# One K load per tile with a matmul for the memory keys, and a new order of routing, weights and halves in an attention-MoE-MLP kernel

**Profile.** The page is one execution under the profiler, slowest core; times in us unless marked ns, Lnnn a source line. Parts: engine busy times, 40 slices in busy tenths (PEclk is TensorE's granted clock), DMA queues, the critical chain, the costliest instruction groups (busy, mean ns, idle before and its releaser), DMA issues.

```text
span 1056.3 us, 16496 instructions
## 1 busy us (share of the span) xinstructions
PE 988.2 (94%) x5904; PEld 809.6 (77%) x5905; DVE 466.1 (44%) x844; ACT 259.3 (25%) x405; POOL 175.5 (17%) x122
## 2 busy tenths in 40 slices
PE   5988677999999999996899999999999999999995
PEld 4877555788888888885688888888888888888884
DVE  5765564422222322224754545454454545445442
ACT  2433331222222222222122223222222222222220
POOL 3022225600064640003700100010010001001001
PEclk9999878999999999999999999999999999999998
DMA  7999837411143341111201101010110101001001
GB/s 258 334 339 322 295 102 218 163 49 40 40 129 120 98 141 40 42 68 52 88 1 40 40 1 41 1 40 1 41 40 0 40 0 40 0 0 40 1 1 40
DMA packets 29773, 88.26 MB, mean 84 GB/s; under 512 B 4512, under 2 KB 4512, under 8 KB 29728
## 3 DMA queue, kind: packets, MB, share of 16 engines
q1 hardware_dynamic: 16432, 49.27, 14.0%
q0 software_dynamic: 8736, 31.49, 8.7%
q10 hardware_dynamic: 4560, 6.88, 1.7%
HBM read 66.08 MB, written 21.54 MB: 83 GB/s over the span
## 4 chain that ended last, share of the span: by engine, by line
PE 83%; DMA 6%; DVE 5%; SPq 2%; issue 2%; ACT 2%; POOL 1%; ACTq 0%; DVEq 0%; POOLq 0%
PE duo L759 8%; PE duo L760 8%; PE duo L761 8%; PE duo L639 4%; PE duo L640 4%; PE duo L641 4%; PE solo L655 4%; PE solo L657 4%; PE solo L656 4%; PE solo L767 4%; PE duo L769 4%; PE duo L767 4%; PE duo L768 4%; PE solo L769 4%; PE solo L768 4%; DMA W_plain<-in_qk 3%
## 5 line engine op out<-in xcount | busy, mean ns | idle before, releaser
L759 PE MATMUL duo<-mem_r,W 128*128 128x512 f32 x384 | 154.4, 402 | 6.3 <-DVE mem L1258 6.3
L760 PE MATMUL duo<-mem_r,W 128*128 128x512 f32 x384 | 152.3, 397 | 0.0
L761 PE MATMUL duo<-mem_r,W 128*128 128x512 f32 x384 | 151.6, 395 | 0.0
L928 ACT ACTIVATE mem<-mem 128x512 f32<-128x512 f32 x96 | 60.7, 632 | 292.6 <-DVE mem L1253 292.6
L1253 DVE TENSOR_SCALAR mem<-duo 128x512 f32<-128x512 f32 x96 | 66.4, 691 | 132.2 <-PE duo L761 131.5
L510 POOL DMA_INDIRECT out<-staging,mem x24 | 23.4, 974 | 503.6 <-DVE staging L1244 499.0
L1260 DVE TENSOR_TENSOR mem_r<-mem,mem_r 128x512 fp32r<-128x512 f32 x96 | 69.0, 719 | 66.9 <-ACT mem_r L930 66.9
L639 PE MATMUL duo<-W,mem_r 128*128 (+1 forms) x208 | 86.9, 418 | 5.9 <-DVE mem_r L1092 3.5
L930 ACT ACTIVATE mem_r<-mem 128x512 fp32r<-128x512 f32 x96 | 60.6, 632 | 127.9 <-DVE mem L1258 127.9
L759 PEld LDWEIGHTS duo<-mem_r,W 128*128 128x128 f32 x384 | 72.7, 189 | 24.1 <-issue 7.9
L842 ACT ACTIVATE mem<-duo 128x512 f32<-128x512 f32 x52 | 31.1, 598 | 234.2 <-PE duo L641 234.2
(11 more groups left out here) (185 smaller groups left out, 1559.9 us busy)
## 6 DMA issues: line engine op xcount, KB each, us to landing
W_plain<-in_qk SPq DMA_DIRECT2D x48, 384.0 KB, 5.5
W_plain<-in_v SPq DMA_DIRECT2D x48, 260.0 KB, 4.9
staging<-in_moe_w POOLq DMA_DIRECT2D x8, 1024.0 KB, 6.9
mem<-xs SPq DMA_DIRECT2D x27, 257.0 KB, 2.7
ys<-mem ACTq DMA_DIRECT2D x26, 256.5 KB, 3.7
mem<-ys SPq DMA_DIRECT2D x6, 1026.0 KB, 5.4
staging<-in_moe_w_in POOLq DMA_DIRECT2D x4, 1024.0 KB, 6.5
staging<-in_moe_w_out POOLq DMA_DIRECT2D x4, 1024.0 KB, 6.3
```

The lines of the kernel that those rows point to most:

```text
L759: nc.tensor.matmul(psA[f % 2], w_in_at(0, kk, f), gxh[j][:, kk, :], start=(kk == 0), stop=False)
L760: nc.tensor.matmul(psA[f % 2], w_in_at(0, kk, f), gxl[j][:, kk, :], start=False, stop=False)
L761: done = nc.tensor.matmul(psA[f % 2], w_in_at(1, kk, f), gxh[j][:, kk, :], start=False, stop=(kk == KD - 1))
```

**Starting point.**

| what | value |
|---|---|
| time, median of 3 (lowest to highest) | 1063.08 us (1061.63 to 1064.17) |
| the profiled execution: time, span | 1058.07 us, 1056.3 us |
| TensorE busy | 988.2 us, 94% of the span |
| VectorE, ScalarE, GpSimd busy | 44%, 25%, 17% |
| DMA moved | 88.26 MB |
| chain that ended last: TensorE, DMA, VectorE | 83%, 6%, 5% |
| loads of q and K | 48 of 384.0 KB |
| loads of V | 48 of 260.0 KB |
| loads of expert weights into `staging` | 8 of 1024.0 KB |

**Reference program.**

```python
# attention: 4 batches, 8 heads, 768 tokens, head size 64; chunks of 32 queries
for c in range(24):
    k_ctx = k[:, :, max(0, 32*c - 16):min(768, 32*c + 40)]     # a window of 56 keys
    k_full = concatenate([mem_k, k_ctx], axis=2)               # and 8 memory keys
    a = softmax(q_c @ k_full.T / 8)
    out[:, :, chunk] = a @ v_full
x = out as (3072, 512)
# MoE: 8 experts, top 1
e_idx = argmax(x @ w_gate + modality_bias[modality_id])
x[mask_e] = gate_w * (relu(x[mask_e] @ w1[e]) @ w2[e])         # 512 -> 1024 -> 512
# MLP
return elu(x @ w_in) @ w_out                                   # 512 -> 2048 -> 512
```

**Patch.** K of a tile is loaded once (152 keys with the halo, then the 8 memory keys) in place of four windows of 64; the scores of a chunk read 56 of these columns, and one matmul for each pair of heads, with all 128 queries as weights, makes the scores of the memory keys. The routing of the last batch goes ahead of the first items on every engine. The first expert's W2 is loaded by SyncE behind the rows of the first items, not by GpSimd. The expert of rank r is put in half r%2, not (r+1)%2, and the wait ahead of `w_in` is changed with it. The tags of a tile's rows, and the ids that go with `y`, are copied by ScalarE, not VectorE.

```diff
-K_COLS = PAIRS * CPT * KEYS
+TILE_KEYS = P + HALO
+K_ROW = TILE_KEYS + MEM
+K_COLS = PAIRS * K_ROW
...
+        def keys_of(g, at, n):
+            return qk_in[g % NBUF].rearrange("p (h c) -> p h c", h=2)[:, :, at:at + n]
         def k_of(g, r, c):
-            at = KEYS * (CPT * r + c)
-            return qk_in[g % NBUF].rearrange("p (h c) -> p h c", h=2)[:, :, at:at + KEYS]
+            return keys_of(g, K_ROW * r + CHUNK * c, WIN)
+        def mem_k_of(g, r):
+            return keys_of(g, K_ROW * r + TILE_KEYS, MEM)
...
         def first_w_at(n):
-            return RANK + HALF * (2 * (n // PIECES)) + PIECE * (n % PIECES)
+            return HALF * (2 * (n // PIECES)) + PIECE * (n % PIECES)
...
 # SyncE, behind the loads of rows[0] and rows[1]
+            for n in range(PIECES):
+                sp.dma_start(*w2_piece(w2, first_raw(PIECES + n), e, n)).then_inc(first_staged[PIECES + n], 16)
...
 # GpSimd, ahead of scatter(BATCH - 1)
-            pool.wait_ge(first_known, 2)
-            e = pool.value_load(first_expert[0:1, 0:1], min_val=0, max_val=E - 1)
-            for n in range(PIECES):
-                pool.dma_start(*w2_piece(w2, first_raw(PIECES + n), e, n)).then_inc(first_staged[PIECES + n], 16)
...
 # GpSimd, split(r)
-                    at = ((r + 1) % 2) * RANK + HALF * (2 * (n // PIECES)) + PIECE * (n % PIECES)
+                    at = (r % 2) * RANK + HALF * (2 * (n // PIECES)) + PIECE * (n % PIECES)
...
 # GpSimd, ahead of the splits of w_in
-            end = pool.value_load(rank_end[0:1, bass.ds(ranks - ranks % 2, 1)], min_val=0, max_val=N_ITEMS)
+            end = pool.value_load(rank_end[0:1, bass.ds(ranks - 1 + ranks % 2, 1)], min_val=0, max_val=N_ITEMS)
             wait_alone(pool, layer2_done, end + 1, pool_seen)
...
 # TensorE, score(g)
                 for r in range(PAIRS):
+                    pair = scores[g % 2][:, 2 * r:2 * r + 2, :]
                     for c in range(CPT):
-                        done = nc.tensor.matmul(psS[g % 2][CHUNK * c:CHUNK * c + CHUNK, 2 * KEYS * r:2 * KEYS * r + 2 * KEYS],
-                                                q_of(g, r, c), k_of(g, r, c), start=True, stop=True)
+                        nc.tensor.matmul(pair[CHUNK * c:CHUNK * c + CHUNK, :, 0:WIN], q_of(g, r, c), k_of(g, r, c), start=True, stop=True)
+                    at = K_COLS + P * r
+                    done = nc.tensor.matmul(pair[:, :, WIN:KEYS], qk_in[g % NBUF][:, at:at + P], mem_k_of(g, r), start=True, stop=True)
...
             def offset_of(rank):
-                return ((rank + 1) % 2) * RANK
+                return (rank % 2) * RANK
...
 # TensorE, behind attention
+            ranks_in(BATCH - 1)
             turn_rows(0, 0, 0)
+            count(BATCH - 1)
             pe.wait_ge(xh_ready, 1)
             pe.wait_ge(xl_ready, 1)
-            layer1(0, RANK, 0, by_piece=True)
-            ranks_in(BATCH - 1)
-            layer1(0, RANK, 1)
+            layer1(0, 0, 0, by_piece=True)
+            layer1(0, 0, 1)
             turn_rows(1, 1, 0)
-            count(BATCH - 1)
...
 # ScalarE
             def high_x(i, j):
                 act.wait_ge(rows_turned, i + 1)
                 nc.scalar.activation(xh[j].rearrange("p k s -> p (k s)"), psX[:, :], ACT.Copy).then_inc(xh_ready, 1)
+                nc.scalar.activation(tags[:, bass.ds(2 * i, 2)], rows[j][:, D:ROW], ACT.Copy).then_inc(tags_ready, 1)
...
                 act.wait_ge(y_ready, i + 2)
+                nc.scalar.activation(y[:, D:D + 1], tags[:, bass.ds(2 * i + 1, 1)], ACT.Copy).then_inc(id_ready, 1)
...
             high_w(0)
+            weigh(BATCH - 1)
+            high_w(1)
             high_x(0, 0)
-            high_w(1)
-            weigh(BATCH - 1)
...
 # VectorE: the copies of tags and ids go, and the order is
+            take_logits(BATCH - 1)
+            choose(BATCH - 1)
+            tag(BATCH - 1)
+            take_ranks(BATCH - 1)
+            place(BATCH - 1)
             low_w(0)
             low_x(0, 0)
             low_w(1)
-            take_logits(BATCH - 1)
-            choose(BATCH - 1)
-            tag(BATCH - 1)
-            low_w(2)
-            take_ranks(BATCH - 1)
-            place(BATCH - 1)
-            low_x(1, 1)
-            low_w(3)
...
 # VectorE: low_x(1, 1) ahead of the tables of item rows; behind them low_w(2), low_w(3), low_h(0)
...
-        program(nc, args, out, dram, mem, mem_r, parts[0], (parts[2], parts[4]), W, staging)
+        program(nc, args, out, dram, mem, mem_r, parts[4], (parts[1], parts[3]), W, staging)
```

More of the change, by code:

```diff
@@ L697, in _ @@
             pe.wait_ge(h_ready, 1)
-            layer1(1, RANK, 0)
+            layer1(1, 0, 0)
             turn_h(0, 0)
-            layer1(1, RANK, 1)
+            layer1(1, 0, 1)
             layer2(0, 0, 0)
@@ L1093, in low_x @@
                                         xh[j].rearrange("p k s -> p (k s)").bitcast(F32), ALU.subtract).then_inc(xl_ready, 1)
-                nc.vector.tensor_copy(tags[:, bass.ds(2 * i, 2)], rows[j][:, D:ROW]).then_inc(tags_ready, 1)
             def low_h(i):
@@ L1109, in take_y @@
                 nc.vector.tensor_scalar(y[:, 0:D], psY[j][:, :], tags[:, bass.ds(2 * i, 1)], None, ALU.mult).then_inc(y_ready, 1)
-                nc.vector.tensor_copy(y[:, D:D + 1], tags[:, bass.ds(2 * i + 1, 1)]).then_inc(id_ready, 1)
+            take_logits(BATCH - 1)
[3 more added lines that the diff above has]
+            place(BATCH - 1)
             low_w(0)
@@ L1136, in _ @@
             nc.vector.tensor_scalar(live[:, 0:1], end_rest[:, E - 1:E], tiles_first, None, ALU.add).then_inc(live_known, 1)
-            low_h(0)
             c.link(nc.vector.tensor_tensor(end_e, end_rest, not_first, ALU.mult))
@@ L1149, in over_ranks @@
                 return r.unsqueeze(1).to_broadcast([1, E, E])
+            low_x(1, 1)
             c.link(nc.vector.tensor_tensor(passed, over_items(end_e), item_id, ALU.is_le))
@@ L1159, in _ @@
             nc.vector.tensor_tensor(item_row, it_sum, at_live, ALU.add).then_inc(rows_known, 1)
+            low_w(2)
+            low_w(3)
+            low_h(0)
             c.link(nc.vector.tensor_scalar(used, tiles_e, 1.0, None, ALU.min))
@@ L1284, in build @@
         with ExitStack() as plain:
-            parts = [plain.enter_context(nc.sbuf_tensor(f"W_plain{n}", [P, cols], F32)) for n, cols in enumerate((RANK, HALF, HALF, HALF, HALF))]
+            parts = [plain.enter_context(nc.sbuf_tensor(f"W_plain{n}", [P, cols], F32)) for n, cols in enumerate((HALF, HALF, HALF, HALF, RANK))]
             mem = plain.enter_context(nc.sbuf_tensor("mem", [P, MEM_COLS], F32))
@@ L1300, in _laid_out @@
     q_t = q.reshape(BATCH, PAIRS, 2, TPB, P, HD).transpose(0, 3, 2, 5, 1, 4).reshape(N_TILES, 2, HD, Q_COLS)
-    k_w = np.stack([np.concatenate([k_pad[:, :, CHUNK * n:CHUNK * n + WIN], mem_k], axis=2) for n in range(n_chunks)], axis=2)
-    k_w = k_w.reshape(BATCH, PAIRS, 2, TPB, CPT, KEYS, HD).transpose(0, 3, 2, 6, 1, 4, 5).reshape(N_TILES, 2, HD, K_COLS)
+    k_w = np.stack([np.concatenate([k_pad[:, :, P * t:P * t + TILE_KEYS], mem_k], axis=2) for t in range(TPB)], axis=2)
+    k_w = k_w.reshape(BATCH, PAIRS, 2, TPB, K_ROW, HD).transpose(0, 3, 2, 5, 1, 4).reshape(N_TILES, 2, HD, K_COLS)
     qk = np.stack([np.concatenate([k_w[:, 0], q_t[:, 0]], axis=2), np.concatenate([q_t[:, 1], k_w[:, 1]], axis=2)], axis=1)
```

**Predicted.** Two places were to decide: attention with the routing behind it, and the hand-over from the experts to the last MLP. The sum was 1063 - 2 (front) + 29 (hand-over) = 1090 us, range 1077 to 1101.

**After the run.** New time over old: 1.0263, so slower.

| what | before | after |
|---|---|---|
| time, median (lowest to highest), timed together | 1062.88 us (1061.63 to 1064.17) | 1090.19 us (1088.69 to 1094.33) |
| ratio, 95% interval | 1 | 1.0263 [1.0232, 1.0294] |
| the profiled execution: time, span | 1058.07 us, 1056.3 us | 1088.69 us, 1087.1 us |
| TensorE busy | 988.2 us | 1017.1 us |
| load of q and K | 384.0 KB, 5.5 us | 288.0 KB, 4.3 us |

The account below looks back on a forecast made before the run.

Parts of the forecast that it names:

- The main cause it named: Hand-over from experts to last MLP: rank 2 sits in w_in's half, so w_in starts at about 491.9 us and w_out queues behind.
- The pause: Last MLP: after three up steps TensorE stands until the first w_out piece at about 530 us; 28 us lost.
- the clock: Last MLP: perhaps 1 to 3 us more lost if TensorE's clock falls in the pause.
- The forecast of the first down step: Last MLP: the first w_out piece, done at 498.4 us before, would be done at about 530.
- The front: Attention with the routing behind it, as a whole: about -2 us, between -8 and +5.
- Attention: Attention stage: about +0.7 us a tile, 16 over 24 tiles, less at most 9.6 from K waits; net about +7.
- The K waits: Attention: smaller K traffic can return at most the 9.6 us that scores waited for K.
- The step that failed: Attention scores: four 128-wide matmuls a tile cost 0.79 us like the gate's, narrower windows return 0.11; about +0.7 a tile.
- The order behind attention: Behind attention: the 9.8 us wait for the first rows swallows attention's loss; last batch's routing and pads move into it.
- The rival: Memory matmuls hide behind windows, front gains nearly 9.6 + 11.5 us, pause shrinks to 20: about 1062; not slower: 0.04 plus 0.03.

**Why the prediction was right, and where three of its terms were wrong.**

The prediction said 1090 us, 27 us slower; the change took 1090.19 against 1062.88. The main cause it named is shown: three experts are in use, rank 2 is the last, and with rank r in half r%2 it sits in the half that `w_in` takes. GpSimd's splits of `w_in` start at 499.89 us, not at 350.89, and `w_out` queues behind them, so that TensorE waits 6.8 us for the first piece of `w_in` and, three up steps later, 19.6 us for the first of `w_out`. With that placing (the parity) alone added to the kernel before, the time rose by 23.6 us (ratio 1.0216); with the parity kept and the places of `w_in` and `w_out` exchanged, the ratio of the whole change fell from 1.0263 to 1.0083 and both waits were gone.

That the sum fits to a microsecond is luck: three terms were off, and their errors cancel. The times show their sizes, one part after the other: parity alone 1.0216, some 23 us; with the new order behind attention (W2 on SyncE and the tags on ScalarE included) but the windowed K, 1.0109, some 11 us less; with the memory matmuls too 1.0263, some 16 us more. The prediction had in effect put 29, -9 and +7 there.

The pause was put at 28 us, with 1 to 3 for the clock; the leg from the experts' end to the end grew by 22.8 us (564.4 to 587.2). The forecast of the first down step was good: near 530 us from an experts' end at 491.9, and it came at 537.89 with that end 8 us later, 38 us behind it in both. What was missed is that the kernel before lost 6.3 us in the same steps to waits for VectorE, of which 1.0 is left. 6.8 + 19.6 + 1.0 - 6.3 is 21.1 us. The clock gives about 2 more: some 1.8 and 1.7 us behind the two pauses, where it was 0.50 and 0.54 and matmuls started every 0.43 us, less 1.5 us that the kernel before had lost in the same way.

The front, all that lies ahead of the experts' end, was put at -2 us, between -8 and +5. In the two profiles the experts ended 8.0 us later (491.88 to 499.89), but the profiled execution of the kernel before was 5 us below its median. By the times the front cost 4.5 to 9 us: 27.3 us less the 22.8 of the last leg, or the ratio of 1.0083, some 9 us, that was left with both pauses gone. So it is at the upper end of that range or beyond, and two terms are in it:

- Attention, put at +7 us net, ended 20.6 us later in the profiles, and put back alone the windowed K took 16 us off the changed kernel's time. The K waits came back almost as said (9.6 to 1.5 us), though in part because the slower tiles leave the loads more time: with quicker scores, as below, 4.7 us of them were left. The step that failed took the price of the gate's four 128-wide matmuls, 0.79 us, for the four memory matmuls, and let the windows keep their pace: +0.7 us a tile. The tiles came every 5.22 us, not every 3.72: +1.50. The four windows of a pair and its memory matmul took 0.33 us each, one after the other. With the memory keys' scores made by matmuls with 32 queries as weights, a pair took 0.26 us and not 0.655; how the excess divides between the 128-wide matmuls' own price and the alternation stays open. Over 24 tiles 1.50 us make 36. It came to 20.6: TensorE had been idle for 16.4 us from 6 to 122 us and was now for 3.6, and its granted clock there was 1.00, not 0.97, some 3 us of its busy time. The Trainium skill, TensorEngine Tiling (Array Packing), section Tiling Modes, says that changing the tiling mode drains TensorE. The traces fit that, since alternating pairs took 0.655 us and the others 0.26, but no row shows a drain as such.
- The order behind attention was expected to swallow the 9.8 us wait for the first rows, about -9 us. It gave some 12: from attention's end to the experts' end it is 369.50 us before and 356.90 after, 368.91 with the parity alone, and 356.96 to 358.33 in the three other kernels with the new order. Part of it lies behind the first layer 1 matmul: from there to the first turn of h in the loop over items it is 47.65 us (152.11 to 199.76) instead of 54.63 (136.59 to 191.22), at a granted clock of 0.93 instead of 0.85. How the 12 us divide between routing, W2 behind the rows and the tags on ScalarE was not tried.

The rival, that the memory matmuls hide behind the windows and the pause shrinks to 20, failed on its first half: the matmuls do not hide. On the second it was nearly right, with a last leg that grew by 22.8 us.

**What to carry to other kernels.**

When buffers alternate by rank, the last user's parity decides what the next stage finds free: count the ranks actually in use (here by the staging loads) and see which half empties first, then give that half to the weights that are needed first. A wait that moves at the head of an in-order queue moves all behind it; here `w_out` paid more than `w_in`. And a small matmul of another shape between matmuls that share the array should be priced where it stands: here it cost 0.33 us for 16 columns and slowed its neighbours as well. Bytes saved on DMA are worth no more than the waits for them: here 4.5 MB gave back at most 8.1 us of waits for K.

**What the runs showed of the hardware that was not expected.**

Matmuls with 32 queries as weights (four side by side) and with all 128, in turn, were both dearer than in a row of their own: 0.33 us for four windows of 112 columns, where four of 128 columns had taken 0.24, and 0.33 us for 16 columns with 128-wide weights, where the gate's matmuls of 8 columns took 0.20 us each in a row. Sixteen extra small matmuls in the 32-query form kept a tile's scores at 1.12 us, against 0.98 without them.
